# Which engine makes the high and low parts of the probability tiles in an attention and mixture-of-experts kernel

## What was changed

Six high parts and six low parts are made in each head, as before, by other engines for some tiles. VectorE makes the high parts of tiles 0, 1 and 2 (before: 0 and 1) and the low parts of 0 and 2 (before: 0 and 1). ScalarE makes the high parts of 3, 4 and 5 (before: 2 to 5), and its split of the next head's queries comes after tile 4 (before: tile 3). GpSimd makes the low parts of 1, 3, 4 and 5 (before: 2 to 5). The waits follow. After the last head the same engines make the same parts as before.

```diff
@@ -411,7 +411,10 @@
 
 
         BY_V = 2
-        BY_AP = C - BY_V
+        HIGH_V = 3
+        HIGH_A = C - HIGH_V
+        LOW_P = (1, 3, 4, 5)
+        LOW_V = (0, 2)
 
         setup_steps = [0]
         setup_first, setup_bits = [0], [0]
@@ -678,13 +681,16 @@
                                 ALU.subtract).then_inc(v_lo_done, 1)
 
             def low_probs(h, kc):
-                pool.wait_ge(hi_done_a, h.i * BY_AP + (kc - BY_V + 1))
+                if kc < HIGH_V:
+                    pool.wait_ge(hi_done_v, h.i * HIGH_V + (kc + 1))
+                else:
+                    pool.wait_ge(hi_done_a, h.i * HIGH_A + (kc - HIGH_V + 1))
                 g.tensor_tensor(probs_lo[:, kc, 0:S], probs[:, kc, 0:S], probs_hi[:, kc, 0:S].bitcast(F32),
                                 ALU.subtract).then_inc(lo_done_p, 1)
 
             def head(h, first=False, second=False, last=False, spare=None):
                 if not first:
-                    for kc in range(BY_V, C):
+                    for kc in LOW_P:
                         low_probs(h.prev(), kc)
                 low_v(h)
                 if not first and not second:
@@ -799,10 +805,10 @@
                 high_parts(side, c)
 
             def head(h, first=False, last=False, spare=None):
-                for kc in range(BY_V, C):
+                for kc in range(HIGH_V, C):
                     if not first:
                         high_probs(h.prev(), kc)
-                    if kc == BY_V + 1 and not last:
+                    if kc == HIGH_V + 1 and not last:
                         high_qk(h.next())
                 if spare:
                     spare()
@@ -847,7 +853,7 @@
             head(LAST.prev(), spare=lambda: high_parts(0, CHUNKS - 2))
             high_parts(0, CHUNKS - 1)
             head(LAST, last=True)
-            for kc in range(BY_V + 1, C):
+            for kc in range(HIGH_V, C):
                 high_probs(LAST, kc)
 
 
@@ -1019,12 +1025,14 @@
                 dve.wait_ge(v_in[h.side], h.turn * 16 + 16)
                 v.tensor_copy(v_hi[:, h.side, :, 0:D], v_raw[:, h.side, :, :]).then_inc(v_hi_done, 1)
 
-            def split_probs(h, count=BY_V):
-
-                for kc in range(count):
+            def split_probs(h, low=LOW_V):
+
+                for kc in range(HIGH_V):
                     dve.wait_ge(exp_done, h.i * C + (kc + 1))
                     v.tensor_copy(probs_hi[:, kc, 0:S], probs[:, kc, 0:S]).then_inc(hi_done_v, 1)
-                    dve.wait_ge(hi_done_v, h.i * BY_V + (kc + 1))
+                    if kc not in low:
+                        continue
+                    dve.wait_ge(hi_done_v, h.i * HIGH_V + (kc + 1))
                     v.tensor_tensor(probs_lo[:, kc, 0:S], probs[:, kc, 0:S], probs_hi[:, kc, 0:S].bitcast(F32),
                                     ALU.subtract).then_inc(lo_done_v, 1)
 
@@ -1174,10 +1182,10 @@
             head(LAST.prev())
             head(LAST, last=True)
             normalise(LAST.prev())
-            split_probs(LAST, BY_V + 1)
-
-            for kc in range(BY_V + 1, C):
-                dve.wait_ge(hi_done_a, LAST.i * BY_AP + (kc - BY_V))
+            split_probs(LAST, range(HIGH_V))
+
+            for kc in range(HIGH_V, C):
+                dve.wait_ge(hi_done_a, LAST.i * HIGH_A + (kc - HIGH_V + 1))
                 v.tensor_tensor(probs_lo[:, kc, 0:S], probs[:, kc, 0:S], probs_hi[:, kc, 0:S].bitcast(F32),
                                 ALU.subtract).then_inc(lo_done_v, 1)
 
@@ -1434,10 +1442,12 @@
             def times_v(h, kc, tail=False, counted=None):
 
 
-                if kc < BY_V or tail:
+                if tail:
                     pe.wait_ge(lo_done_v, h.i * BY_V + (kc + 1))
+                elif kc in LOW_V:
+                    pe.wait_ge(lo_done_v, h.i * BY_V + (LOW_V.index(kc) + 1))
                 else:
-                    pe.wait_ge(lo_done_p, h.i * BY_AP + (kc - BY_V + 1))
+                    pe.wait_ge(lo_done_p, h.i * len(LOW_P) + (LOW_P.index(kc) + 1))
                 if kc == 0:
                     pe.wait_ge(v_lo_done, h.i + 1)
                     pe.wait_ge(out_read, h.i + 2)
```

## The computation

```python
def _attn_ref(q, k, v, proj):          # 2 batches x 8 heads, 768 rows, 64 columns
    ...
    q_bits = (np.einsum('bhsd,dk->bhsk', q, proj) > 0).astype(np.int64)
    k_bits = (np.einsum('bhsd,dk->bhsk', k, proj) > 0).astype(np.int64)
    ...
    mask = q_bucket[:, :, :, None] == k_bucket[:, :, None, :]
    scores = scale * np.matmul(q, k.transpose(0, 1, 3, 2))
    scores = np.where(mask, scores, -1000000000.0)
    scores = scores - np.max(scores, axis=-1, keepdims=True)
    attn = np.exp(scores)
    attn = attn / (np.sum(attn, axis=-1, keepdims=True) + 1e-09)
    return np.matmul(attn, v).astype(np.float32)

def reference(**kwargs):
    attn_out = _attn_ref(...)
    x = attn_out.transpose(0, 2, 1, 3).reshape(B * S, H * D)      # 1536 x 512
    x = _moe_ref(x=x, **moe_kwargs)        # 8 experts, 512 -> 1024 -> 512, one per token
    return _moe2_ref(x=x, **moe2_kwargs)   # 512 -> 2048 -> 512, h * relu6(h + 3) / 6
```

## Baseline

| | |
|---|---|
| median of three runs | 777.09 us (774.84 to 778.55) |
| profiled execution | 775.94 us, span 774.1 us |
| mean granted TensorE clock | 0.985 |
| TensorE busy | 733.0 us, 95% of the span |
| VectorE busy | 449.2 us, 58% |
| ScalarE busy | 345.2 us, 45% |
| GpSimd busy | 214.3 us, 28% |
| GpSimd's `probs_lo` (line 682) | 60 of 1851 ns, 109.3 us; idle before them 96.8 us |

### Its profile

How to read it: one execution, slowest core, us unless ns; L and a number is a source line. 1 busy time by engine, 2 the same in 40 slices (tenths; PEclk the granted TensorE clock), 3 DMA queues, 4 the chain that set the end, 5 groups by cost and what they waited for, 6 DMA issues and landing times.

```text
span 774.1 us, 11949 instructions
## 1 busy us (share of the span) xinstructions
PE 733.0 (95%) x4460; PEld 623.1 (80%) x4460; DVE 449.2 (58%) x771; ACT 345.2 (45%) x535; POOL 214.3 (28%) x187
## 2 busy tenths in 40 slices
PE   4899999999999985899999999999999999999996
PEld 3677787777777764799999999878888888888885
DVE  5667777777788788467666667834442223222221
ACT  2455556666556652245554444533333223232222
POOL 3146665567776651711110000000001000020002
PEclk9999999999999998699999999999999999999999
DMA  5774445444444303656556754430000000010001
GB/s 114 198 202 107 116 109 123 111 106 118 113 107 116 84 12 102 233 179 225 182 200 225 244 200 178 168 110 1 0 1 19 36 1 1 0 55 1 0 1 54
DMA packets 67482, 80.34 MB, mean 104 GB/s; under 512 B 41660, under 2 KB 44756, under 8 KB 66932
## 3 DMA queue, kind: packets, MB, share of 16 engines
q1 hardware_dynamic: 62420, 69.33, 30.7%
q0 software_dynamic: 2240, 7.34, 2.9%
q10 hardware_dynamic: 2784, 3.18, 1.2%
HBM read 56.53 MB, written 9.45 MB: 85 GB/s over the span
## 4 chain that ended last, share of the span: by engine, by line
PE 62%; issue 14%; POOL 14%; DVE 4%; DMA 2%; ACT 2%; POOLq 1%; SPq 0%; DVEq 0%; ACTq 0%
PE score_ps L1572 11%; PE score_ps L1574 11%; PE score_ps L1573 11%; POOL probs_lo L682 9%; PE out_pair L1572 7%; PE out_pair L1574 7%; PE out_pair L1573 7%; POOL x_rows L665 2%; POOL v_lo L677 1%; POOL blend L661 1%; DMA w_raw<-in_moe_w 1%; POOL w_lo L672 1%; PE prep_ps L1561 1%; PE prep_ps L1379 1%; PE out_pair L1446 1%
## 5 line engine op out<-in xcount | busy, mean ns | idle before, releaser
L682 POOL TENSOR_TENSOR probs_lo<-probs,probs_hi 128x768 fp32r<-128x768 f32 x60 | 109.3, 1851 | 96.8 <-ACT probs_hi L781 96.8
L1333 DVE SCALAR_TENSOR_TENSOR y_all<-y_all,out_pair 128x512 f32<-128x512 f32 x48 | 33.0, 688 | 138.5 <-ACT y_all L915 138.5
L1210 DVE TENSOR_TENSOR w_lo<-w_raw,w_hi 128x1024 fp32r<-128x1024 f32 x74 | 90.2, 1222 | 20.0 <-ACT w_hi L791 20.0
L1002 DVE TENSOR_REDUCE rowmax<-score_ps 128x1 f32<-128x768 f32 x96 | 89.9, 953 | 17.2 <-PE score_ps L1393 16.2
L915 ACT ACTIVATE y_all<-out_pair,three 128x512 f32<-128x512 f32 x48 | 33.1, 690 | 139.8 <-PE out_pair L1574 139.8
L751 POOL DMA_INDIRECT out<-y_all,target_i x12 | 11.9, 988 | 289.6 <-ACT y_all L930 287.7
L1572 PE MATMUL out_pair<-yT_hi,w_hi 128*128 128x512 f32 x192 | 74.8, 389 | 2.3 <-DVE yT_lo L1271 2.3
L1572 PE MATMUL score_ps<-w_hi,h_hi 128*128 128x512 f32 x192 | 75.1, 391 | 1.0 <-DVE h_lo L1340 1.0
L791 ACT ACTIVATE w_hi<-w_raw 128x1024 fp32r<-128x1024 f32 x74 | 75.3, 1055 | 0.4 <-issue 0.4
L1573 PE MATMUL score_ps<-w_lo,h_hi 128*128 128x512 f32 x192 | 74.7, 389 | 0.0
L1574 PE MATMUL score_ps<-w_hi,h_lo 128*128 128x512 f32 x192 | 74.7, 389 | 0.0
(11 more groups left out here) (226 smaller groups left out, 1710.2 us busy)
## 6 DMA issues: line engine op xcount, KB each, us to landing
w_raw<-in_moe_w SPq DMA_DIRECT2D x32, 1024.0 KB, 7.4
w_raw<-in_moe_w_in SPq DMA_DIRECT2D x4, 1024.0 KB, 5.8
w_raw<-in_moe_w_out SPq DMA_DIRECT2D x4, 1024.0 KB, 7.5
qk_raw<-in_q SPq DMA_DIRECT2D x16, 192.0 KB, 3.5
qk_raw<-in_k SPq DMA_DIRECT2D x16, 192.0 KB, 3.5
v_raw<-in_v SPq DMA_DIRECT2D x16, 192.0 KB, 2.4
k_pair<-q_ext SPq DMA_DIRECT2D x16, 192.0 KB, 3.0
k_pair<-qk_lo SPq DMA_DIRECT2D x16, 192.0 KB, 3.3
```

The lines of the kernel that those rows point to most:

```text
L682: g.tensor_tensor(probs_lo[:, kc, 0:S], probs[:, kc, 0:S], probs_hi[:, kc, 0:S].bitcast(F32), ALU.subtract).then_inc(lo_done_p, 1)
L1002: v.reduce_max(rowmax[:, h.side, c:c + 1], score_ps[c % 2][:, 0:S], AX.X).then_inc(max_taken, 1)
L1210: return v.tensor_tensor(w_lo[side][:, cols], w_raw[side][:, cols], w_hi[side][:, cols].bitcast(F32), ALU.subtract)
```

## Forecast, written ahead of the run

TensorE was taken to bound the 16 heads (95% busy). Earlier low parts and blend, less VectorE's extra high part, were to save about 0.4 us a head in 15 heads, 6 us: 777.1 to 771 us, range 765 to 783.

## Timing with the edit

The kernel now needs 0.64% more time.

The changed kernel takes 782.0 us, the median of 14 runs (779.52 to 783.9); the kernel before took 777.32 us in the runs beside them. The ratio is 1.0064, with a 95% interval of 1.0053 to 1.0075: slower by about 4.7 us. The profiled execution took 781.85 us, its span is 780.1 us.

The account below looks back on a forecast made before the run.

Parts of the forecast that it names:

- GpSimd begins earlier, and TensorE's wait for it goes: Low parts in each head: GpSimd starts near 187.5, finishes about 1.8 us earlier; TensorE's 0.37 us wait before the last tile goes.
- The negated maximum contends with GpSimd's blend: End of each head: VectorE's negated maximum takes 0.95 us beside GpSimd's blend; with the blend moved ahead, part of this goes.
- VectorE pays one more high part, 0.55 us, mostly taken up by idle time: VectorE in each head: the added high part costs 0.55 us, mostly absorbed by its idle time before later maxima.
- the sum of 6 us gained: All forecast gains and costs together: about 0.4 us a head in 15 heads, 6 us; the tail unchanged.
- The strongest way to the other side: Row maxima up to 1.3 us later, some 0.7 us a head reaching TensorE, about 787 us; slower by over 0.5%: 0.20.
- At most some 13 us of waits can be gained: TensorE's waits in the 16 heads: 8.8 us for GpSimd's low parts and 4.6 us at the row maxima's turn.

## Looking back

### Why the prediction was wrong

The main cause of the measured outcome: VectorE's low part of tile 2 begins 0.42 us behind GpSimd's low part of tile 1, stands (makes no headway) until that is done, and takes 2.48 us instead of 0.96. With the third high part, 0.55 us, the row maxima of the next head begin 1.99 us later after the first high part, and TensorE waits for them: 15.5 us in its weight loads over the heads, a wait that the kernel before did not have. Six heads in the middle take 17.81 us each instead of 17.06, and the kernel 782.0 us instead of 777.32, where 771 was forecast. With the low parts of tiles 1 and 2 exchanged between the two engines, so that GpSimd's first low part runs beside maxima that VectorE reads from PSUM (the memory that TensorE writes its products to) and not from SBUF (where `probs` and its parts lie), every one of VectorE's low parts took 0.96 us, a head 16.78 us instead of 17.81, and the kernel 0.9936 times the time before, where the change gave 1.0064.

Point by point:

- GpSimd begins earlier, and TensorE's wait for it goes: right. TensorE's waits for GpSimd's low parts went from 8.8 to 0.5 us.
- The negated maximum contends with GpSimd's blend; the blend moves ahead, and part of that goes: right in the mechanism. The median of that instruction went from 0.95 to 0.16 us, and TensorE's waits at the turn of the maxima from 4.6 to 0.9 us. But 2.8 us of these 3.7 came back at the weight loads right behind, which went from 0.3 to 3.1 us.
- VectorE pays one more high part, 0.55 us, mostly taken up by idle time: this is the step that failed. The price of the high part was right, and with it alone on VectorE (the low parts of tiles 1 and 2 exchanged) the first maximum came 0.47 us later and cost nothing that shows. What the sum of 6 us gained put at nothing is VectorE's low parts: they keep their 0.96 us only while GpSimd does not read SBUF beside them. In the kernel before, GpSimd began its low parts 1.0 us after VectorE had ended its own; the change begins them in the midst of VectorE's. VectorE's share of the change was 1.99 us a head, not 0.55.
- The strongest way to the other side: VectorE's third high part runs beside GpSimd's first low part and ends only with it, 0.7 us a head, about 787 us. The kind of loss was named, the instruction was not. The high part comes first, as GpSimd begins behind the second one, and takes 0.55 us still (at most 0.56); it is GpSimd's low part that is held a little (2.08 us instead of 1.83), and VectorE's low part behind it stands. That 0.7 us a head is close to the 0.75 us measured in the middle heads (17.06 to 17.81) is luck: the 0.75 came from another instruction, and what was gained at GpSimd's low parts is already taken off it. Over all sixteen heads the profiles differ by 0.44 us a head, 6.5 us in all, and the time rose by 4.7 us and not by 10.
- At most some 13 us of waits can be gained, because TensorE's own work stays the same. As a bound this held. With the meeting removed the kernel gained 4.7 us (770.89 against 775.62). It says nothing of what new waits may cost.

That it is the meeting, and not the order of the tiles or VectorE's load, shows in one wait moved by one high part. With every engine's work and order as in the changed kernel, VectorE's low part then came 0.05 us ahead of GpSimd's: VectorE's took 0.96 us, GpSimd's 2.60 instead of 1.83, the waits for the maxima fell to 0.4 us, and 12.6 us of waits for GpSimd's low part of tile 1 appeared, part of them because it also began 0.46 us later; the time, 1.0069 times that before, was as bad. The loss is not in proportion to the delay of the maxima: a GpSimd instruction added to the kernel before put the maxima 1.06 us later, and six heads in the middle took 17.10 us each, against 17.06; the change's 1.99 us went beyond what TensorE had to spare.

The Trainium skill states the rule, in "SBUF — State Buffer", section "Who interferes with whom": "A DVE instruction with two SBUF inputs contends with a GpSimd instruction that reads SBUF", and which of the two blocks is decided by the order of issue. The traces agree: 2.48 us for VectorE's subtraction where GpSimd's was first, 2.60 us for GpSimd's where VectorE's was first, and 0.96 us beside GpSimd for VectorE's subtraction that has one input in PSUM. Read beside the diff, it would have pointed at the low part ahead of the run.

### What to carry to other kernels

Before work is moved between VectorE and GpSimd, lay the two timelines over each other: a price read in a stretch where the other engine was idle holds only there. Let the two meet where VectorE reads PSUM, and keep apart the instructions of both that read only SBUF, where one waited for the other in every run in which they met; which tile goes to which engine can matter more than how many. A wait that is taken away is worth what the next one behind it leaves, so look also for the engine whose start moves, and for what it will now run beside.

### What the runs showed of the hardware

- When a VectorE subtraction of two SBUF tiles and a GpSimd one meet, they run one after the other: 2.48 us for the second if it is VectorE's (0.96 alone), 2.60 us if it is GpSimd's (1.83 alone). The one that waited went next, ahead of the other engine's next instruction: GpSimd's second low part, right behind its first, took 2.55 us.
- A VectorE copy that rounds 128x768 elements from SBUF to SBUF stood in the same way: 1.61 us instead of 0.55 behind the added GpSimd instruction.
- An instruction of six columns can stand for a whole GpSimd instruction: the negated maximum took 0.95 us beside GpSimd's blend (0.90 us) and 0.16 us without it.
- VectorE's reductions from PSUM kept their length beside GpSimd's low parts: 0.94 to 0.96 us over 96 of them after the change.
